# A stage table of its own for the first preparation and the first two recurrence steps

## The edit

The preparation of step 0 and the steps 0 and 1 follow a table of their own, `EARLY`; the other steps keep `SLOT`. Several steps are split so that a table can place the halves apart: the TensorE products from the VectorE work that reads them (`ru`/`re`, `ak`/`ae`, `rv`/`ve`, `y`/`ye`), the output product into its two sums (`y1`, `y2`), and each level's product into the inverse and its transpose (`T0` to `T3`). In `SLOT` the transpose `T2` stands behind stage 8, where it was part of stage 7. For this the buffer `t_b` is doubled and used in turn by level. The 30 weight pieces are still cut 6, 12 and 12 to a pass, but at other stages, some of them two at one stage. Two products (`rv`, `s0`) wait in addition for the reading of `ru`.

```diff
+        t_b = [sb(f"t_b{q}", [PB, NPP, C], BF16) for q in range(2)]
...
-        SLOT = ("z P", "u", "P", "s", "sum ru", "P", "y", "decay S0 P O0", "s0", "S1 S2 P O1", "ak", "S3 P O2", "rv", "S4 P", "bt kt P", "")
-        CHAIN, NEXT = ("z", "u", "s", "sum", "ru", "y", "decay"), ("s0", "ak", "rv", "bt", "kt")
+        SLOT = ("z P", "u", "P", "T0 s", "sum ru re", "T1 P", "y1 y2 ye", "decay S0 P O0", "T2 s0", "T3 S1 S2 P O1", "ak ae", "S3 P O2",
+                "rv ve", "S4 P", "bt kt P", "")
+        EARLY = ("z", "u", "", "T0 s", "ru sum", "T1", "y1 re", "T2", "y2 decay", "T3 ye O0", "ak S0 O1", "s0 ae S2 O2",
+                 "rv S1 S3", "S4 ve bt", "kt", "")
+        CHAIN, NEXT = ("z", "u", "s", "sum", "ru", "re", "y1", "y2", "ye", "decay"), ("s0", "ak", "ae", "rv", "ve", "bt", "kt")
+        TURN = ("T0", "T1", "T2", "T3", "T4")
...
-        CUT_AT = [(-1, i) for i in range(10, 16)] + [(g, i) for g in range(2) for i in range(1, 13)]
+        CUT_AT = [(-1, i) for i in (8, 8, 10, 10, 11, 15)]
+        CUT_AT += [(g, i) for g in range(2) for i in (1, 2, 4, 4, 6, 6, 8, 8, 9, 10, 10, 15)]
...
-                for step in SLOT[i].split():
+                for step in EARLY[i].split():
                     if step in NEXT and step != "s0":
                         run(step, 0, 0)
+                    if step in TURN:
+                        run("gt", 0, TURN.index(step))
...
-                    for step in SLOT[i].split():
+                    for step in (EARLY if g < 2 else SLOT)[i].split():
...
+                        if step in TURN and g + 1 < NS:
+                            run("gt", g + 1, TURN.index(step))
...
                     if k < NL - 1:
-                        tiles(P_X, xt_b, t_b, start="none").then_inc(p_x, 1)
-                    tiles(P_XT, t_b, xt_b, start="none").then_inc(p_xt, 1)
+                        tiles(P_X, xt_b, t_b[k % 2], start="none").then_inc(p_x, 1)
+                if kind == "gt" or (kind, k) == ("g", NL - 1):
+                    tiles(P_XT, t_b[k % 2], xt_b, start="none").then_inc(p_xt, 1)
...
-                if kind == "y":
+                if kind == "y1" and not first(g):
+                    pe.wait_ge(e_s, ends(g + 1))
+                    pe.wait_ge(e_s0, ends(g))
+                    tiles(P_D, s0, r[g % 2], start="first", passes_on=True)
+                if kind == "y2":
                     pe.wait_ge(e_s, ends(g + 1))
                     pe.wait_ge(e_rv, g + 1)
-                    if not first(g):
-                        pe.wait_ge(e_s0, ends(g))
-                        tiles(P_D, s0, r[g % 2], start="first", passes_on=True)
                     pe.wait_ge(e_ru, g + 1)
```

More of the change, by code:

```diff
@@ L81, in recurrence_and_experts @@
         xf = sb("xf", [PB, NPP, C])
-        n_b, x_b, xt_b, t_b = (sb(n, [PB, NPP, C], BF16) for n in ("n_b", "x_b", "xt_b", "t_b"))
+        n_b, x_b, xt_b = (sb(n, [PB, NPP, C], BF16) for n in ("n_b", "x_b", "xt_b"))
+        t_b = [sb(f"t_b{q}", [PB, NPP, C], BF16) for q in range(2)]
         rf, rl_b, yt_b = xf, x_b, n_b
@@ L192, in raw_dmas, with cuts @@
             return sum(2 if k == 2 else 1 for k in STAGED[i][1])
-        CUT_AT = [(-1, i) for i in range(10, 16)] + [(g, i) for g in range(2) for i in range(1, 13)]
+        CUT_AT = [(-1, i) for i in (8, 8, 10, 10, 11, 15)]
+        CUT_AT += [(g, i) for g in range(2) for i in (1, 2, 4, 4, 6, 6, 8, 8, 9, 10, 10, 15)]
+        def cuts(g, i):
+            return [n for n, at in enumerate(CUT_AT) if at == (g, i)]
         assert len(CUT_AT) == len(PIECES)
@@ L212, in schedule @@
                 run(kind, 0, k)
-                for step in SLOT[i].split():
+                for step in EARLY[i].split():
                     if step in NEXT and step != "s0":
                         run(step, 0, 0)
+                    if step in TURN:
+                        run("gt", 0, TURN.index(step))
                     if step in SCALE:
                         run("scale", 1, SCALE.index(step))
-                if (-1, i) in CUT_AT:
-                    run("cut", 0, CUT_AT.index((-1, i)))
+                for n in cuts(-1, i):
+                    run("cut", 0, n)
             for g in range(NS):
@@ L240, in schedule @@
                                 run(kind_, u + (kind_ == "xs"), (m, j))
-                    if (g, i) in CUT_AT:
-                        run("cut", 0, CUT_AT.index((g, i)))
+                    for n in cuts(g, i):
+                        run("cut", 0, n)
                 if u >= 0 and g % 2:
@@ L434, in run @@
                     pool.wait_ge(rf_ok, g + 1)
-                    pool.tensor_tensor(rl_b[:, :, :], rf[:, :, :], t_b[:, :, :], ALU.subtract).then_inc(rl_ok, 1)
+                    pool.tensor_tensor(rl_b[:, :, :], rf[:, :, :], t_b[NL % 2][:, :, :], ALU.subtract).then_inc(rl_ok, 1)
                 if kind == "cut":
@@ L532, in prepare @@
                     pe.wait_ge(e_r, g + 1)
-                    tiles(P_XT, t_b, xt_b).then_inc(p_yt, 1)
+                    tiles(P_XT, t_b[NL % 2], xt_b).then_inc(p_yt, 1)
                 if kind == "c":
@@ L536, in prepare @@
                     pe.wait_ge(e_yt, g + 1)
-                    tiles(P_X, xt_b, t_b, start="none")
+                    tiles(P_X, xt_b, t_b[NL % 2], start="none")
                     tiles(P_X, xt_b, rl_b, start="none")
-                    tiles(P_X, yt_b, t_b, start="none").then_inc(p_x, 1)
+                    tiles(P_X, yt_b, t_b[NL % 2], start="none").then_inc(p_x, 1)
                 if kind == "ak":
@@ L548, in prepare @@
                     pe.wait_ge(r_landed[g % 2], 16 * (g // 2 + 1))
+                    pe.wait_ge(e_ru, g)
                     pe.wait_ge(e_s0, ends(g))
@@ L645, in run @@
                     pe.wait_ge(s_const, NC_FIRST)
-                if kind in ("n", "seed", "t", "g", "x0", "r", "yt", "c", "ak", "rv", "bt", "kt", "s0"):
+                if kind in ("n", "seed", "t", "g", "gt", "x0", "r", "yt", "c", "ak", "rv", "bt", "kt", "s0"):
                     prepare(kind, g, x)
-                elif kind in ("z", "u", "s", "ru", "y"):
+                elif kind in ("z", "u", "s", "ru", "y1", "y2"):
                     chain(kind, g)
@@ L672, in run @@
                         copy(x_b[:, :, :], pt(P_X)).then_inc(e_x, 1)
+                if kind == "gt" or (kind, x) == ("g", NL - 1):
                     act.wait_ge(p_xt, NL * g + x + 1)
@@ L802, in run @@
                     dve.wait_ge(p_n, g + 1)
-                    nc.vector.tensor_tensor(t_b[:, :, :], pt(P_T), wide(pair), ALU.mult).then_inc(pair_ok, 1)
+                    nc.vector.tensor_tensor(t_b[1][:, :, :], pt(P_T), wide(pair), ALU.mult).then_inc(pair_ok, 1)
                     dve.wait_ge(pair_ok, g + 1)
-                    nc.vector.tensor_tensor(xt_b[:, :, :], t_b[:, :, :], wide(eye_b), ALU.add).then_inc(x0_ok, 1)
+                    nc.vector.tensor_tensor(xt_b[:, :, :], t_b[1][:, :, :], wide(eye_b), ALU.add).then_inc(x0_ok, 1)
                     nc.vector.tensor_tensor(nf[:, :, :], pt(P_T), wide(lower), ALU.mult).then_inc(e_n, 1)
@@ L810, in run @@
                     dve.wait_ge(p_t, NL * g + x + 1)
-                    nc.vector.tensor_tensor(t_b[:, :, :], pt(P_T), wide(level_mask[x]), ALU.mult).then_inc(e_t, 1)
+                    nc.vector.tensor_tensor(t_b[x % 2][:, :, :], pt(P_T), wide(level_mask[x]), ALU.mult).then_inc(e_t, 1)
                 if kind == "r":
                     dve.wait_ge(p_r, g + 1)
-                    nc.vector.scalar_tensor_tensor(t_b[:, :, :], pt(P_T), -1.0, wide(eye), ALU.mult, ALU.add).then_inc(e_r, 1)
+                    nc.vector.scalar_tensor_tensor(t_b[(NL + x) % 2][:, :, :], pt(P_T), -1.0, wide(eye), ALU.mult, ALU.add).then_inc(e_r, 1)
                     nc.vector.scalar_tensor_tensor(rf[:, :, :], pt(P_T), -1.0, wide(eye), ALU.mult, ALU.add).then_inc(rf_ok, 1)
-                if kind == "ak":
+                if kind == "ae":
                     dve.wait_ge(p_ak, g + 1)
@@ L829, in run @@
                     final.then_inc(e_kt, 1)
-                if kind == "rv":
+                if kind == "ve":
                     dve.wait_ge(p_rv, g + 1)
+                    if g == 0:
+                        dve.wait_ge(s_const, NC_ALL)
                     for h, rows in enumerate(HALF):
@@ L852, in run @@
                     final.then_inc(t0_ok, 1)
-                if kind == "ru":
+                if kind == "re":
                     dve.wait_ge(p_ru, g + 1)
@@ L858, in run @@
                     final.then_inc(e_ru, 1)
-                if kind == "y":
+                if kind == "ye":
                     dve.wait_ge(p_y, g + 1)
```

## What the kernel has to compute

```python
# for each batch and head, t = 0 .. 767
y[t] = r[t] @ state
Sa = state @ a[t]
state = state * w[t][None, :] - outer(Sa, b[t]) + outer(v[t], k[t])
# then, on the rows of y
h = max(x @ w1, x @ w2, x @ w3);  x2 = h @ w_out            # 320 -> 768 -> 320
h = x2 @ w_in;  g = h * tanh(softplus(h))                   # 320 -> 2048
out = g @ w_out                                             # 2048 -> 320
```

## The kernel as it stood

| what | value |
|---|---|
| median of 3 runs | 1225.5 us (1222.99 to 1228.16) |
| the profiled execution | 1226.72 us, span 1224.8 us |
| granted clock of TensorE over the span | 0.986 |
| TensorE busy (PE) | 1156.6 us, 94% |
| VectorE (DVE) | 565.4 us, 46% |
| ScalarE (ACT) | 563.9 us, 46% |
| GpSimd (POOL) | 495.3 us, 40% |
| chain that ended last, by engine | PE 87%, DVE 5%, POOL 3%, ACT 3%, issue 2% |

### Profiler output for the unedited kernel

The page is one execution under the profiler, slowest core; times in us unless marked ns, Lnnn a source line. Parts: engine busy times, 40 slices in busy tenths (PEclk is TensorE's granted clock), DMA queues, the critical chain, the costliest instruction groups (busy, mean ns, idle before and its releaser), DMA issues.

```text
span 1224.8 us, 49324 instructions
## 1 busy us (share of the span) xinstructions
PE 1156.6 (94%) x22128; PEld 1070.7 (87%) x22128; DVE 565.4 (46%) x962; ACT 563.9 (46%) x1348; POOL 495.3 (40%) x559
## 2 busy tenths in 40 slices
PE   4767999999999999999999999999999999999998
PEld 3667989988988989988989998999898898999887
DVE  5655634635544535543553463463453554442120
ACT  2653355355345345435435525535534634543415
POOL 6653146137137126316325415513703612612607
PEclk9977999999999999999999999999999999999999
DMA  6543133132222223222213213213312222311202
GB/s 201 157 107 97 45 101 93 45 90 71 62 86 81 72 73 89 75 71 75 84 57 97 82 37 109 86 45 97 87 49 89 68 73 75 86 34 32 83 15 65
DMA packets 99713, 96.08 MB, mean 78 GB/s; under 512 B 50992, under 2 KB 82480, under 8 KB 99248
## 3 DMA queue, kind: packets, MB, share of 16 engines
q1 hardware_dynamic: 99504, 92.94, 26.9%
HBM read 85.03 MB, written 3.93 MB: 73 GB/s over the span
## 4 chain that ended last, share of the span: by engine, by line
PE 87%; DVE 5%; POOL 3%; ACT 3%; issue 2%; DMA 0%; POOLq 0%; ACTq 0%; DVEq 0%
PE bank L598 33%; PE bank L466 20%; PE bank L639 13%; PE bank L621 8%; PE bank L483 3%; PE bank L490 3%; PE bank L506 2%; PE bank L496 2%; PE bank L544 2%; DVE t_b L811 1%; PE bank L572 1%; POOL wl L453 1%; DVE t_b L803 1%; POOL gl L447 1%; DVE nf L806 1%
## 5 line engine op out<-in xcount | busy, mean ns | idle before, releaser
L447 POOL TENSOR_TENSOR gl<-room,gh 128x256 fp32r<-128x256 f32 x192 | 147.9, 773 | 173.8 <-ACT room L740 173.0
L811 DVE TENSOR_TENSOR t_b<-bank,level 128x512 bf16<-128x512 f32 x120 | 82.6, 688 | 258.3 <-PE bank L466 258.3
L453 POOL TENSOR_TENSOR wl<-room,wh 128x320 fp32r<-128x320 f32 x192 | 169.1, 881 | 30.6 <-ACT wh L660 28.4
L660 ACT ACTIVATE x_b<-bank 128x512 bf16<-128x512 f32 x120 | 71.2, 593 | 150.4 <-PE bank L466 149.8
L639 PE MATMUL bank<-wh,gh 128*128 128x320 f32 x384 | 121.5, 316 | 9.3 <-POOL wl L453 8.6
L598 PE MATMUL bank<-x_hi,w_hi 128*128 128x256 f32 x648 | 119.4, 293 | 6.1 <-issue 5.1
L598 PE MATMUL bank<-x_hi,w_in_hi 128*128 128x256 f32 x576 | 117.6, 312 | 5.0 <-ACT room L740 4.0
L740 ACT ACTIVATE gh<-bank 128x256 fp32r<-128x256 f32 x192 | 73.8, 384 | 100.7 <-PE bank L598 100.0
L639 PE MATMUL bank<-wh,gl 128*128 128x320 f32 x384 | 118.4, 308 | 0.0
L639 PE MATMUL bank<-wl,gh 128*128 128x320 f32 x384 | 118.4, 308 | 0.0
L660 ACT ACTIVATE wh<-room 128x320 fp32r<-128x320 f32 x192 | 90.2, 470 | 58.5 <-PE bank L639 45.5
(11 more groups left out here) (120 smaller groups left out, 2476.6 us busy)
## 6 DMA issues: line engine op xcount, KB each, us to landing
room<-wo SPq DMA_DIRECT2D x192, 160.0 KB, 2.4
st<-bk SPq DMA_DIRECT2D x24, 512.0 KB, 4.1
dec<-wdec SPq DMA_DIRECT2D x24, 260.0 KB, 3.4
ak<-a_in SPq DMA_DIRECT2D x48, 128.0 KB, 4.1
r<-rv_in SPq DMA_DIRECT2D x24, 256.0 KB, 3.0
v<-rv_in SPq DMA_DIRECT2D x24, 256.0 KB, 3.0
tv<-vt_in SPq DMA_DIRECT2D x48, 80.0 KB, 2.6
vu<-vt_in SPq DMA_DIRECT2D x48, 80.0 KB, 2.6
```

The source lines that it names most:

```text
L447: pool.tensor_tensor(gl[:, n % M2 % GT, :], gr[:, n % GR, :], gh[:, n % M2 % GT, :], ALU.subtract).then_inc(gl_ok, 1)
L453: pool.tensor_tensor(wl[:, n % WS, :], wr[:, n % WR, :], wh[:, n % WS, :], ALU.subtract).then_inc(wl_ok, 1)
L660: return nc.scalar.activation(o, i, ACT.Copy, scale=scale)
L811: nc.vector.tensor_tensor(t_b[:, :, :], pt(P_T), wide(level_mask[x]), ALU.mult).then_inc(e_t, 1)
```

## Forecast, written ahead of the run

TensorE was taken to bound the steady part (293.87 us busy of 300), so only the head could gain: 1.05 + (6.08 - 3.44) = 3.7 us off 1225.5 gives 1221.8 us; predicted 1221.5 us, range 1214 to 1228.

## On the chip

The edit cost 0.53% of the run time.

The changed kernel takes 1231.78 us (median of 8 runs, 1229.77 to 1233.37) against 1225.67 us before: the ratio is 1.0053, with a 95% interval of 1.004 to 1.0065. It is slower by half a per cent, where 1221.5 us was forecast.

A forecast was written before the change was run, and what follows sets the result against it.

The forecast's parts named there:

- The steady part at zero: From the third unit of work on: TensorE, busy 293.87 us of 300, computes the same there; change put at zero.
- The first pass as a floor: Head, first of three preparations: 28.51 us, no recurrence step beside it, taken as the least the other two can take.
- The excess of the second pass: Head, second preparation: 29.56 us, 1.05 us above the first pass, all counted as gain.
- The excess of the third pass: Head, third preparation: 34.59 us, 6.08 us above the first pass; all but 3.44 us counted as gain.
- the idle stretch of 3.44 us: Head, third preparation: idle stretch for which the trace shows no other engine as cause; expected to stay.
- The other side: Head: paired weight cuts delay levels on ScalarE and GpSimd, some 1.2 us lost in five places, 1232 us; slower 0.10.
- The idle time ahead of the first expert product: End of the head: 5.14 us stay, because the splitting of the product's input keeps its place behind the last scatter.
- 3.7 us off: Whole kernel: sum of the second and third passes' gains, 1.05 + (6.08 - 3.44), off 1225.5 us.

## Afterwards

### Why the prediction was wrong

The kernel became slower by 0.53% because the new table puts the masking of the r-v product on VectorE behind a scaling for the step after, while the correction products, which end each preparation on TensorE, stand behind a transposition that has to wait for that masking. With the masking alone put back ahead of the remainder (the step `r`, whose result the correction products need) the kernel takes 0.997 of the time before instead of 1.0053, 1220.1 us instead of 1231.8, and with only scaling and masking exchanged 0.9963, 1220.9 us.

**The steady part at zero.** Right, to some 0.1%. With the old order and the old weight cuts in the head, and the rest of the change in place, the kernel takes 0.9999 of the time before (0.9987 to 1.001). TensorE of the changed kernel is busy for 294.13 us of 300 in a steady stretch, where it was 293.87.

**The first pass as a floor, "since the new table leaves its levels and its tail in the same order".** This is the step that failed. The forecast took the first of the three preparations of the head (a pass, 28.51 us before) as the least that the other two could come down to, and nothing as able to lengthen it. The levels did keep their pace: the second reading of the remainder starts at 34.61 us in the first pass, before it was 35.00. The tail did not keep its order. Before, VectorE masked the r-v product (1.39 us) ahead of the remainder, in a gap, and scaled behind it. The lines are from the kernel before: VectorE's timeline with the masking (L833), the second reading of the remainder (L815) and the scaling (L791), then the correction products from the chain of waits.

```profile
32.69 1.39 DVE L833 TENSOR_TENSOR rvu<-bank,upper 64x512 f32<-64x512 f32 x2 [1.86 <-PE bank L466]
...
35.00 0.68 DVE L815 SCALAR_TENSOR_TENSOR xf<-bank,eye 128x512 f32<-128x512 f32 x1
35.60 2.24 DVE L791 TENSOR_TENSOR ak<-ak,cum 64x512 f32<-64x512 f32 x2
...
62.61 0.68 DVE L815 SCALAR_TENSOR_TENSOR xf<-bank,eye 128x512 f32<-128x512 f32 x1
...
98.35 0.68 DVE L815 SCALAR_TENSOR_TENSOR xf<-bank,eye 128x512 f32<-128x512 f32 x1
```

```profile
37.34 0.94 PE bank L466 x48
...
66.35 1.49 PE bank L466 x34
...
101.02 1.42 PE bank L466 x33
```

The new table names the masking (`ve`) one stage on, as `S4 ve`. VectorE takes its instructions in the order of the table, so that it now does, behind the remainder, the scaling `S4` (2.24 us) and then the masking (1.39 us). The second transposition (`kt`) waits for the masking, because it writes the PSUM bank that the masking reads, and the correction products stand behind that transposition in TensorE's order, though they need nothing of it. From the second reading of the remainder to the correction products it was 2.34, 3.74 and 2.67 us in the three passes before and is 5.43, 5.43 and 5.53 us after: 7.64 us more, against 6.56 us by which the first expert product starts later. The rest of the head thus gave back 1.1 us. As a floor the 28.51 us were too low besides: with the masking put back the first pass still took 29.39 us (9.83 to 39.22). The error was to read the new table for what moves on TensorE and to pass over the letters `ve`, a VectorE step, whose reader on TensorE stands in front of the path.

The Trainium skill says on its page "Perfetto Trace Analysis", section "Tensor Engine Instruction (MATMUL, LD_WEIGHTS)", that the queues of ScalarE, VectorE and GpSimd are strictly first in, first out, and that TensorE's reorders within limits: it can pull weight loads ahead of matmuls in flight. The trace agrees: the correction products started 3.15 us after their last input was there, behind a transposition that waited.

**The excess of the second pass, 1.05 us, as gain.** Little of it came back. With the masking put back the second pass takes 29.3 us (39.22 to 68.54) where it was 29.56. The output product no longer stands in front of a level's product, but its place in the chain was taken by VectorE: the decay of the state and the scaling of the output now stand ahead of the masking of the last level, in the changed kernel from 57.19 to 60.6 us, and TensorE waited 1.6 us for the scaled output.

**The excess of the third pass: 2.64 us gain, and the idle stretch of 3.44 us stays.** The sign was right and the split wrong. With the masking put back the third pass takes 29.9 us (68.54 to 98.47) where it was 34.59, 4.66 us less, and the stretch of 3.44 us is gone. It goes with the places of the weight cuts: TensorE shows one of 3.4 to 3.9 us in the third pass of all three kernels with the old places (the kernel before, the new table with the old cuts, the old table with the old cuts), and none over 0.9 us in the three with the new ones. The traces point to late instructions. Among the DMA queues of the profile one (q8) carries instructions in packets of 16 KB, and the three stretches ended 1.46, 1.49 and 1.50 us after such a packet had landed (at 85.17, 92.70 and 86.36 us); the 19 shorter stretches without a releaser, up to 1.2 us long, that TensorE shows between 20 and 95 us in the six traces also ended 1.2 to 1.6 us after one. No run tested this, and why the packet came late with the old places is not shown.

**The other side, as forecast: paired weight cuts delay level after level, 1232 us.** The time came true and the cause did not. With the masking put back and the cuts still paired the loss was gone, and with the cuts alone in their old places the kernel took 1233.8 us, no less than the changed kernel. ScalarE did wait 2.19 us for late raw weights in the third pass, ahead of three copies and a transposed inverse; with the masking put back it still waited 1.66 us there. What the pairing costs by itself was not measured, since with the old places the idle stretch of 3.9 us came back too.

**The idle time ahead of the first expert product, 5.14 us, as unchanged.** Nearly right: it was 4.33 us after the change and 4.90 us with the masking put back.

What the forecast summed up, 3.7 us off, is by chance about what the change is worth without the misplaced masking: 0.997 of the time before (0.9948 to 0.9991), with the first expert product 3.35 us sooner (106.43 for 109.78). Its terms did not come out so: the first pass took 0.88 us more, the second 0.24 less, the third 4.66 less.

### What to carry to other kernels

When a step is split so that its halves can be placed apart, follow each half to its reader, on every engine: what the reader waits for, and what stands behind the reader in its engine's order. A step with slack may move later only so far that its reader does not come to wait in front of the path; here one unhurried product group of 2.24 us placed ahead of it cost 2.7 us in each of three passes. And a pass taken as a floor has to be read in the new order engine by engine, not in the order of the engine that bounds the rest.

### What the runs showed of the hardware

VectorE's products of two operands in SBUF took up to three times as long while GpSimd worked. The two decay products of the second pass took 0.98 us in the kernel before, while GpSimd did nothing, and 2.79 us in the changed kernel, while GpSimd subtracted two weight pieces (from 56.85 us, for 2.77 us). The lines are from the timeline of VectorE, before and then after (start us, us, engine, line, operation, operands, count):

```profile
52.53 0.98 DVE L845 TENSOR_TENSOR tv<-tv,suf 40x320 f32<-40x320 f32 x2
```

```profile
57.19 2.79 DVE L870 TENSOR_TENSOR tv<-tv,suf 40x320 f32<-40x320 f32 x2
```

The scaling `S4` that stood in the path was stretched likewise: its two products took 2.24 us beside the subtraction of the remainder on GpSimd (35.37 to 36.89 us), the second of them 1.55, and 1.39 us together where the masking was put ahead of it and it began after that subtraction. The masking, which reads its product from PSUM, took 1.36 us for its two products beside a subtraction and a scaling on GpSimd (in the first pass of the kernel with the masking put back ahead of the remainder) and 1.39 us where GpSimd was idle. The Trainium skill, "SBUF — State Buffer", section "SBUF: two separate sides", says that the two engines share a pair of ports which one of them holds for a whole instruction, and that a VectorE instruction with two SBUF inputs needs it against a GpSimd instruction that reads SBUF; these rows agree.

The wait also cost clock in that pass. In the changed kernel TensorE was idle for 3.74 us ahead of the transposition of the first pass and came back at the lower of its two levels, 1.2 GHz, a PEclk near 0.5; the three groups of correction products took 1.42 us where they had taken 0.94. It is no main cause: the kernel before ran at the lower level too in its third pass (PEclk 0.50 from 86 to 102 us), and the clock over the span was 0.986 in both. The windows show it, of the kernel before from 36 us and then of the changed one from 36 to 44 us (stretch and length, busy us of PE, PEld, DVE, ACT and POOL, PEclk, DMA share, GB/s):

```profile
36.00:40.00 4.00, 3.26 (x112) 2.88 (x110) 3.80 (x7) 2.83 (x8) 4.00 (x4) 1.00 0.02 7
```

```profile
36.00:40.00 4.00, 1.08 (x6) 0.75 (x8) 2.82 (x3) 0.42 (x1) 0.89 (x1) 0.62 0.00 0
40.00:44.00 4.00, 4.00 (x101) 3.88 (x100) 1.99 (x6) 1.01 (x2) 0.99 (x1) 0.52 0.02 4
```
